# Frequency filter and two expert layers: half of the filters kept on chip, a combined way back of one matmul, last pieces in other banks

## The edit

The signs of I2J and of half of the sign table are turned, so that the imaginary products can be added to the real ones before the matmul. For the first seven steps of the chunks 2 to 4 ("combined" steps, 21 of 32) ScalarE copies the two halves of the BX result crosswise into bank 1, VectorE multiplies the swapped and the straight result, adds them, and TensorE does I2 alone. The other steps keep two matmuls. All eight filters of chunk 1 have places of their own and serve chunk 3 again; the last chunk goes through its groups in reverse order and takes its first three filters from the ring, where chunk 2 left them. 21 of 32 filter loads and sign passes remain. The places of the kept filters are those of the first tile's operands later, so the operand load waits for 24 products. Pieces of the first three chunks use one bank instead of two; the last seven go to the banks 2 and 3, and the wait for all of them is put off to the second `down` of pair 0. From step 7 on TensorE does BX before A. Loads are issued in another order, sign and the first two filters by ScalarE; one of three warm-up matmuls is gone. The last `down` is done one half after the other, each half evacuated and stored by itself.

```diff
@@ -51,7 +51,36 @@
 PREP_AT = 3
 OP_PIECES = ((0, 2), (2, 4), (4, 6), (6, 7))
 NOP = len(OP_PIECES)
-FIRST_OP = NG - NOP - 1
+FIRST_OP = NG - NOP - 2
+
+def group_of(i):
+
+    c, g = ORDER[i // GROUPS], i % GROUPS
+    return c, (GROUPS - 1 - g if i // GROUPS == len(ORDER) - 1 else g)
+
+
+KEEP_END = GROUPS
+RING_END = 2 * GROUPS
+REUSE_END = 3 * GROUPS + FSLOTS
+
+
+def filter_loaded_at(i):
+
+    if i < RING_END:
+        return i
+    if i < 3 * GROUPS:
+        return i - 2 * GROUPS
+    if i < REUSE_END:
+        return RING_END - 1 - (i - 3 * GROUPS)
+    return i
+
+
+def ring_slot(i):
+
+    if i < RING_END:
+        return (i - KEEP_END) % FSLOTS
+    return (RING_END - 1 - (i - 3 * GROUPS) % FSLOTS - KEEP_END) % FSLOTS
...
@@ -90,7 +119,7 @@
             m["BX"][c, 64 + k1], m["BX"][s, 64 + k1] = -si, co
             m["I2"][k1, c], m["I2"][64 + k1, c] = co, -si
             m["I2"][k1, s], m["I2"][64 + k1, s] = si, co
-    m["I2J"][0:64], m["I2J"][64:P] = m["I2"][64:P], -m["I2"][0:64]
+    m["I2J"][0:64], m["I2J"][64:P] = -m["I2"][64:P], -m["I2"][0:64]
...
+        with ExitStack() as early:
+            f_kept = sbuf(early, "f_kept", [P, GROUPS, 2, XCOL])
...
-            return ps[:, n % 2, 0:IJ * ICOL]
+            return ps[:, 2 + (n - LAST_I) % 2 if n >= LAST_I else 0, 0:IJ * ICOL]
...
+        ps_swap = ps[:, 1, 0:XCOL]
...
+        def combined(i):
+
+            return i >= GROUPS and i % GROUPS < PIECES
+
+        def combined_to(i):
+            return sum(1 for k in range(i) if combined(k))
+
+        def filt(i):
+
+            if filter_loaded_at(i) < KEEP_END:
+                return f_kept[:, i % GROUPS]
+            return f_ring[:, ring_slot(i)]
+
+        def ring_loads(i):
+
+            return sum(1 for k in range(KEEP_END, filter_loaded_at(i) + 1)
+                       if filter_loaded_at(k) == k and ring_slot(k) == ring_slot(i))
+
+        def wait_filter(eng, i):
+            if filter_loaded_at(i) < KEEP_END:
+                eng.wait_ge(f_kept_loaded[i % GROUPS], 16)
+            else:
+                eng.wait_ge(f_loaded[ring_slot(i)], 16 * ring_loads(i))
+
+        def signs_done(i):
+
+            return sum(1 for k in range(filter_loaded_at(i) + 1) if filter_loaded_at(k) == k)
...
@@ -235,10 +297,13 @@
 
             def load_f(i):
                 c, g = group_of(i)
-                if i >= FSLOTS:
-                    sp.wait_ge(prod_ready, i - FSLOTS + 1)
-                sp.dma_start(f_ring[:, i % FSLOTS].rearrange("p a n -> p (a n)"),
-                             f_dev[c // B, :, g]).then_inc(f_loaded[i % FSLOTS], 16)
+                dst = filt(i).rearrange("p a n -> p (a n)")
+                if i < KEEP_END:
+                    sp.dma_start(dst, f_dev[c // B, :, g]).then_inc(f_kept_loaded[i], 16)
+                elif filter_loaded_at(i) == i:
+                    if i >= KEEP_END + FSLOTS:
+                        sp.wait_ge(prod_ready, i - FSLOTS + 1)
+                    sp.dma_start(dst, f_dev[c // B, :, g]).then_inc(f_loaded[ring_slot(i)], 16)
...
@@ -280,24 +345,28 @@
             load_x(0)
             sp.dma_start(mat("BX"), mats_dev[:, P:2 * P]).then_inc(mat_loaded["BX"], 16)
             load_x(1)
-            sp.dma_start(sign[:], sign_dev).then_inc(sign_loaded, 16)
+            sp.dma_start(mats[:, 2 * P:], mats_dev[:, 2 * P:]).then_inc(mat_loaded["back"], 16)
             load_x(2)
-            load_f(0)
-            sp.dma_start(mats[:, 2 * P:], mats_dev[:, 2 * P:]).then_inc(mat_loaded["back"], 16)
             load_x(3)
-            load_f(1)
+            load_f(2)
             load_x(4)
-            load_f(2)
-            for i in range(5, XSLOTS):
-                load_x(i)
+            load_f(3)
+            load_x(5)
+            load_f(4)
+            load_x(6)
+            load_f(5)
+            load_x(7)
+            load_f(6)
+            load_f(7)
             sp.wait_ge(zeroed, 2)
             sp.dma_start(y0[:, :, TOK:].rearrange("o p t -> p o t"), pad_zero[:]).then_inc(pad_stored, 16)
             for i in range(NG):
-                if FSLOTS <= i + FSLOTS - 1 < NG:
+                if KEEP_END <= i + FSLOTS - 1 < NG:
                     load_f(i + FSLOTS - 1)
                 if i and i + XSLOTS - 1 < NG:
                     load_x(i + XSLOTS - 1)
                 if i == FIRST_OP - 2:
+                    sp.wait_ge(prod_ready, 3 * GROUPS)
...
             store_out(2 * NS - 1, 0)
-            store_out(2 * NS - 1, 1)
+            at = (NS - 1) * 2 * T + T
+            for o in range(DH):
+                sp.wait_ge(end_evac[o], 1)
+                sp.dma_start(out_dev[o, :, at:at + T], ystage[:, 1, o * T:o * T + T]).then_inc(y_stored[1], 16)
             sp.wait_ge(y_stored[0], 16 * 2 * NS)
-            sp.wait_ge(y_stored[1], 16 * 2 * NS)
+            sp.wait_ge(y_stored[1], 16 * (2 * NS + 1))
...
-                pe.matmul(dst, mat("I2"), prod_r[:, i % 2, :], start=True, stop=False)
-                pe.matmul(dst, mat("I2J"), prod_i[:, i % 2, :], start=False, stop=True).then_inc(r_done, 1)
+                if combined(i):
+                    pe.matmul(dst, mat("I2"), prod_r[:, i % 2, :], start=True, stop=True).then_inc(r_done, 1)
+                else:
+                    pe.matmul(dst, mat("I2"), prod_r[:, i % 2, :], start=True, stop=False)
+                    pe.matmul(dst, mat("I2J"), prod_i[:, i % 2, :], start=False, stop=True).then_inc(r_done, 1)
...
             def part_i(n):
                 pos, j0, nj = piece_cols(n)
                 pe.wait_ge(back_ready, GROUPS * (pos + 1))
-                if n >= 2:
-                    pe.wait_ge(i_evac, n - 1)
+                if LAST_I <= n < LAST_I + 2:
+                    pe.wait_ge(spec_ready, NG)
+                elif n :
+                    pe.wait_ge(i_evac, n if n < LAST_I else n - 1)
...
             pe.wait_ge(zeroed, 1)
-            for _ in range(3):
+            for _ in range(2):
...
             for i in range(1, NG):
-                if i + 2 < NG:
+                if i + 1 < GROUPS:
                     part_a(i + 2)
-                if i + 1 < NG:
                     part_x(i + 1)
+                else:
+                    if i + 1 < NG:
+                        part_x(i + 1)
+                    if i + 2 < NG:
+                        part_a(i + 2)
                 part_r(i)
...
+                if v == NU - 1 and done is d12_done:
+                    pe.wait_ge(lo_ready, v + 1)
+                    for o in range(DH):
+                        at = (7 + 2 * fi + o) * P
+                        cols = slice(at, at + P)
+                        pe.matmul(out_bank(o, t), w_hi[p][:, cols], g_hi[:, tile, :], start=False, stop=False,
+                                  skip_group_check=True)
+                        pe.matmul(out_bank(o, t), w_lo[p][:, cols], g_hi[:, tile, :], start=False, stop=False,
+                                  skip_group_check=True)
+                        last = pe.matmul(out_bank(o, t), w_hi[p][:, cols], g_lo[:, tile, :], start=False, stop=True,
+                                         skip_group_check=True)
+                        last.then_inc(last_half if o == 0 else d12_done, 1)
+                    return
...
-                    pe.wait_ge(i_evac, NPIECE)
+                    pe.wait_ge(i_evac, LAST_I)
...
+                if v == 0:
+                    pe.wait_ge(i_evac, NPIECE)
...
+            def swap_halves(i):
+                act.wait_ge(x_done, i + 1)
+                if combined_to(i):
+                    act.wait_ge(swapped_ready, combined_to(i))
+                act.copy(ps_swap[0:64], ps_x(i)[64:P])
+                act.copy(ps_swap[64:P], ps_x(i)[0:64]).then_inc(swap_ready, 1)
...
+                wait_stage_stored(act, 2 * NS - 1, 1)
+                act.wait_ge(last_half, 1)
+                act.activation(ystage[:, 1, 0:T], out_bank(0, 1), ACT.Copy, scale=1.0 / 6.0).then_inc(end_evac[0], 1)
+                act.wait_ge(d12_done, NU)
+                act.activation(ystage[:, 1, T:2 * T], out_bank(1, 1), ACT.Copy, scale=1.0 / 6.0).then_inc(end_evac[1], 1)
 
...
+            act.dma_start(sign[:], sign_dev).then_inc(sign_loaded, 16)
+            for i in range(2):
+                c, g = group_of(i)
+                act.dma_start(f_kept[:, i].rearrange("p a n -> p (a n)"),
+                              f_dev[c // B, :, g]).then_inc(f_kept_loaded[i], 16)
             for i in range(NG + 1):
+                if i + 1 < NG and combined(i + 1):
+                    swap_halves(i + 1)
...
+                wait_filter(dve, i)
+                dve.tensor_tensor(prod_r[:, i % 2, :], ps_x(i), filt(i)[:, 0, :], ALU.mult)
+                dve.wait_ge(signed, signs_done(i))
+                dve.tensor_tensor(prod_i[:, i % 2, :], ps_x(i), filt(i)[:, 1, :],
                                   ALU.mult).then_inc(prod_ready, 1)
+
+            def combine(i):
+                dve.wait_ge(swap_ready, combined_to(i) + 1)
```

(40 more changed lines are left out.)

## What the kernel has to compute

```python
def _attn_ref(x, filt_r, filt_i):            # x: (2, 3008, 256)
    X = np.fft.rfft(x, axis=1)
    F = (filt_r + 1j * filt_i)[None, :, :]
    y = np.fft.irfft(X * F, n=x.shape[1], axis=1)
    return y.astype(np.float32)

def _moe_ref(x, w_in, w_out):                # 6016 tokens, 256 -> 2048 -> 256
    h = x @ w_in
    g = np.where(h > 0.0, h, 1.0 * (np.exp(np.minimum(h, 0.0)) - 1.0))
    return (g @ w_out).astype(np.float32)

def _moe2_ref(x, w_in, w_out):
    h = x @ w_in
    g = h * np.clip(h + 3.0, 0.0, 6.0) / 6.0
    return (g @ w_out).astype(np.float32)
```

## The kernel as it stood

| | |
|---|---|
| median of 3 runs | 1119.72 us (1117.58 to 1120.87) |
| profiled execution, own time | 1119.74 us |
| its span in the trace | 1117.9 us |
| PE busy | 1106.2 us (99%) |
| VectorE (DVE) busy | 743.9 us (67%) |
| ScalarE (ACT) busy | 750.9 us (67%) |
| GpSimd (POOL) busy | 289.9 us (26%) |
| granted TensorE clock (the profiled run's mean) | 0.999 of full |

### Profiler output for the unedited kernel

One profiled execution on the slowest core, in us unless ns is written; L12 is line 12 of the kernel. 1 busy time (PEld: TensorE's weight loads), 2 busy tenths in 40 slices (PEclk: granted clock), 3 DMA queues, 4 the chain that ended last, 5 costly groups with the idle time before them and its releaser, 6 DMA issues.

```text
span 1117.9 us, 13357 instructions
## 1 busy us (share of the span) xinstructions
PE 1106.2 (99%) x4840; PEld 891.0 (80%) x4840; DVE 743.9 (67%) x912; ACT 750.9 (67%) x1113; POOL 289.9 (26%) x228
## 2 busy tenths in 40 slices
PE   8999999999999999999999999999999999999998
PEld 4666788888888888888888788888888888888886
DVE  6777466666667666666677866666666665666665
ACT  0222588888788888888899766665666566666654
POOL 3877402102102111111288821111120120120000
PEclk9999999999999999999999999999999999999999
DMA  9977300200200200200311200200101001100000
GB/s 251 278 254 240 114 1 1 74 1 1 74 1 0 74 1 1 74 1 1 112 38 57 93 1 1 74 1 25 50 1 37 37 1 37 38 1 1 38 1 37
DMA packets 31185, 59.30 MB, mean 53 GB/s; under 512 B 3600, under 2 KB 19856, under 8 KB 31120
## 3 DMA queue, kind: packets, MB, share of 16 engines
q1 hardware_dynamic: 24784, 48.10, 13.2%
q10 hardware_dynamic: 6336, 10.36, 2.7%
HBM read 39.94 MB, written 18.51 MB: 52 GB/s over the span
## 4 chain that ended last, share of the span: by engine, by line
PE 91%; ACT 4%; DVE 2%; issue 1%; DMA 1%; POOL 0%; ACTq 0%
PE ps L390 43%; PE ps L381 13%; PE ps L380 13%; PE ps L379 13%; PE ps L347 2%; PE ps L322 2%; PE ps L338 2%; PE ps L339 2%; PE ps L330 2%; DVE e L643 1%; ACT e L516 1%; DMA w_raw<-w_dev 1%; ACT e L518 1%; ACT w_hi L495 1%; DVE g_lo L657 1%
## 5 line engine op out<-in xcount | busy, mean ns | idle before, releaser
L657 DVE TENSOR_TENSOR g_lo<-e,g_hi 128x502 fp32r<-128x502 f32 (+1 forms) x288 | 277.9, 992 | 136.0 <-ACT g_hi L548 135.8
L381 PE MATMUL ps<-op_lo,w_hi 128*128 128x502 f32 x672 | 261.9, 390 | 0.0
L379 PE MATMUL ps<-op_hi,w_hi 128*128 128x502 f32 x672 | 261.8, 390 | 0.0
L380 PE MATMUL ps<-op_hi,w_lo 128*128 128x502 f32 x672 | 261.2, 389 | 0.0
L390 PE MATMUL ps<-g_hi,w_hi 128*128 128x502 f32 x768 | 236.3, 389 | 2.0 <-ACT ystage L487 2.0
L390 PE MATMUL ps<-g_lo,w_hi 128*128 128x502 f32 x768 | 237.3, 390 | 0.9 <-DVE g_lo L657 0.7
L390 PE MATMUL ps<-g_hi,w_lo 128*128 128x502 f32 x768 | 235.5, 387 | 0.0
L726 POOL TENSOR_TENSOR op_lo<-op_raw,op_hi 128x1004 fp32r<-128x1004 f32 (+1 forms) x48 | 100.4, 2091 | 490.5 <-ACT op_hi L503 490.5
L390 PEld LDWEIGHTS ps<-g_hi,w_hi 128*128 128x128 f32 x768 | 144.0, 188 | 31.8 <-ACT ystage L487 2.4
L390 PEld LDWEIGHTS ps<-g_lo,w_hi 128*128 128x128 f32 x768 | 143.7, 188 | 31.8 <-DVE g_lo L657 3.2
L390 PEld LDWEIGHTS ps<-g_hi,w_lo 128*128 128x128 f32 x768 | 144.5, 188 | 29.3
(11 more groups left out here) (53 smaller groups left out, 1149.6 us busy)
## 6 DMA issues: line engine op xcount, KB each, us to landing
f_ring<-f_dev SPq DMA_DIRECT2D x32, 384.0 KB, 4.6
op_raw<-y SPq DMA_DIRECT2D x36, 251.0 KB, 3.6
x_ring<-x_dev SPq DMA_DIRECT2D x32, 192.0 KB, 5.1
y<-ystage SPq DMA_DIRECT2D x12, 502.0 KB, 2.8
out_dev<-ystage SPq DMA_DIRECT2D x12, 502.0 KB, 2.8
y<-ystage ACTq DMA_DIRECT2D x24, 235.0 KB, 3.1
w_raw<-w_dev ACTq DMA_DIRECT2D x16, 256.0 KB, 4.7
w_raw<-w_dev SPq DMA_DIRECT2D x16, 256.0 KB, 3.0
```

Source lines behind the costliest of these rows:

```text
L379: pe.matmul(out, w_hi[p][:, cols], hi, start=start, stop=False, skip_group_check=True)
L380: pe.matmul(out, w_lo[p][:, cols], hi, start=False, stop=False, skip_group_check=True)
L381: pe.matmul(out, w_hi[p][:, cols], lo, start=False, stop=True, skip_group_check=True).then_inc(done, 1)
L657: return dve.tensor_tensor(g_lo[:, tiles, :], e[:, tiles, :], f32(g_hi[:, tiles, :]), ALU.subtract)
```

## A guess before measuring

TensorE was taken to bound the transform stage from the second chunk on; of at most 13.4 us from 21 saved matmuls only part arrives, and 1.2 + 3 + 3 + 1.5 + 1 + 1.2, about 11 us, gave 1109 us, between 1103 and 1117.

## On the chip

About level: a run takes 0.2% less time than it did.

The changed kernel takes 1117.44 us (median of 20 runs, 1115.2 to 1119.75) against 1119.63 us (20 runs, 1117.58 to 1123.03). The ratio is 0.998 with a 95% interval of 0.9973 to 0.9987: faster, but by 2.2 us and not by 11, and 0.44 us above the upper end of the stated range.

The account below looks back on a forecast made before the run.

Parts of the forecast that it names:

- first chunk, shorter warm-up: Start of the kernel: one warm-up matmul fewer gives about 1 us.
- second chunk: Transform steps whose filters are all still loaded: the ScalarE loop, 11.1 us per three steps against 11.7, leaves about 1.2 us.
- third chunk: Transform steps that load no filters: weights land sooner, so the saved matmul gives about 3 us.
- fourth chunk: Last transform chunk: gives about 3 us, as GpSimd's low operands of the first tile soon become the limit.
- last pieces in other banks: Last pieces moved to other banks: takes away most of TensorE's 2.0 us wait for ScalarE, about 1.5 us.
- end: End of the kernel: split evacuation halves a 1.01 us copy and the last store, about 1.2 us.
- The filters kept on chip give nothing by themselves in the first chunk: First chunk: keeping filters on chip was claimed to bring no gain by itself.
- The loop on ScalarE: Second chunk: weight load to conversion 7.5 us, then conversion, swap, piece copy, next issues: about 11.1 us per three steps.
- its rival: Combined steps: swap, three VectorE passes and single piece bank chain at 4.4 us, not 3.91; about 1127 us; slower: chance 0.06.
- VectorE's third pass fits: Combined steps: VectorE's added third pass of 0.55 us per step still fits into 3.27 us.
- the forecast's estimate of 0.9 us for both: Combined steps: ScalarE's two half-height swap copies take about 0.9 us together, estimated from 0.55 us copies.

## Afterwards

### Why the prediction was wrong

The main cause: the one-matmul way back did shorten TensorE's work, but the time came back as waits for work that ScalarE and GpSimd take strictly in order. Three edits to the changed kernel together brought it from 1117.44 us to 1108.05, ratio to the kernel before 0.9899 (0.9882 to 0.9915) instead of 0.998 (0.9973 to 0.9987):

- ScalarE copies a finished piece out of its bank ahead of the new swap, not behind it. Alone this gave 1114.63 us, ratio 0.9954 (0.9939 to 0.9968), clear of the changed kernel.
- The filters that are to be kept are loaded at the old pace. The changed kernel issues them all at once, ahead of the first weight loads. With them held, GpSimd's wait for weights in the first 38 us fell from 7.9 us to 1.1, and step 7 (the last of the first chunk; the landmark is VectorE's second transpose) came at 32.8 us. In six traces of kernels that load them at once it came at 35.5 to 38.4 us, 37.0 in the changed kernel itself, and in the kernel before at 34.8. The time alone was 1113.78 us, ratio 0.9961 (0.9936 to 0.9986), which overlaps that of the changed kernel.
- Six of the weight loads are issued two steps earlier. Alone this gave 1115.75 us, ratio 0.9971 (0.9959 to 0.9983), which overlaps too.

So a gain of 11 us could be had from this design, and the change as it stood reached 2.2. The third edit removes a limit that the change met and did not make, so it is not known whether the change could have reached the 11 us with its own two faults mended. How the 9.1 us between the two ratios divide among the three is open as well.

Term by term, forecast against one trace of each kernel (the mean effect of a term alone is not measured unless a run is named):

| term | forecast, us | measured, us |
|---|---|---|
| first chunk, shorter warm-up | -1 | +2.2 by step 7 |
| second chunk | -1.2 | +0.9 |
| third chunk | -3 | -2.8 |
| fourth chunk | -3 | -1.2 |
| last pieces in other banks | -1.5 | -0.35 |
| end | -1.2 | -0.65 |

- **"The filters kept on chip give nothing by themselves in the first chunk" failed.** They cost, by the order of their loads. The prediction gave no reason for the zero. Two weight loads of the first chunk tell it. With the filters loaded at once the first took 8.2 to 9.0 us from issue to landing in six traces, and the second landed at 29.7 to 32.0 us, however early it was issued; in the two traces with the filters held, the sums could begin 5.9 and 6.5 us after the issue of the first, and the second was not waited for. GpSimd takes the weight sums ahead of the next sign pass, so late weights hold VectorE and TensorE. The comparison with the kernel before is weaker than that with the held filters: its first weight load took 9.94 us too, and GpSimd's waits for filters and weights in the first 38 us were 16.7 us together, 18.2 in the changed kernel and 13.5 with the filters held. So with the loads at once step 7 came 2.5 to 5.7 us later than in the two traces with the filters held, and 0.7 to 3.7 us later than in the kernel before. In the profiled execution of the changed kernel all of that loss stands at step 0 already (+2.66 us); in the five others, which started 1 to 4 us earlier, it came between step 0 and step 7 (23.3 to 25.3 us, against 21.6 before and 20.5 with the filters held). The Trainium skill, page "DMA: Bandwidth & Descriptors", section "Issuing engines are not separate DMA queues", says that transfers started by different engines run on the same 16 DMA engines and interleave; these traces agree, as the weight load was ScalarE's and the filters SyncE's, and holding back the latter sped up the former.
- **"The shorter warm-up gives about 1 us" failed.** With the filters loaded at once nothing of an earlier start is left at step 7: with the old start put back the first transpose came 3.1 us earlier (12.74 against 15.87), but step 7 only 0.2 us earlier, for the second weight load landed at 30.34 us against 30.51, and the ratio was 0.9986 (0.9977 to 0.9996). With the third warm-up matmul alone put back it was 0.9978 (0.9968 to 0.9988), the same as the change within the intervals. What the start is worth with the filters held no run tells. The first two A matmuls took 2.05 and 2.07 us in the profiled execution, in others with two warm-ups 2.03 and 1.12, 1.50 and 1.13, or 1.72 and 1.12, while a later one takes 1.02. The Trainium skill, page "TensorE: Matmul & The Clock Gate", section "Part 1: The HAM clock gate (the "warmup" mystery)", says that the number of slow matmuls at the start differs from run to run; by these rows it does.
- **The loop on ScalarE was the right mechanism in the second chunk, mis-sized.** The forecast had a loop of weight load, sums, conversion, swap and piece copy of 11.1 us for three steps against 11.7, a gain of 1.2 us for the chunk; measured was a loss of 0.9. The first conversion of the chunk waited 2.96 us for GpSimd, and with its 1.37 us it stood ahead of the swap and the piece copy; TensorE was idle for 1.66 us, and behind that its granted clock was 0.76 and 0.75 on average of the next two stretches of 3.5 us, so that the next A matmul took 1.91 us instead of 1.02; in these 7 us the clock cost about 1.7 us beside the idle time, by an estimate from the two means, and no term of the forecast had it. It is not the whole of the loss: with the old start put back the granted clock was full from 15 to 120 us, and the chunk still took 29.48 us, against 29.08 in the kernel before. With the weight loads issued earlier it took 28.32.
- **The third chunk came out as forecast (-2.8 against -3), for another reason.** The undisturbed step took 3.57 us, not 3.27: the pieces have one bank now, and their copy stood behind the swap. The prediction had a chain through swap and piece bank only as its rival, at 4.4 us per step. With the copy first the undisturbed step took 3.27 us. That VectorE's third pass fits was right.
- **The fourth chunk: right engine, wrong place.** GpSimd was named as the limit through its last low operands. What held was one sign pass behind the four operand sums: VectorE waited 2.27 us for it. The chunk gave 1.2 us instead of 3. No run moved this pass alone. The piece copy behind the swap has a part in it too: with the copy first the chunk took 24.48 us instead of 25.94, 2.7 under the kernel before.
- **"The last pieces in other banks take away most of the 2.0 us wait" failed.** The wait is gone at the first `down`, but 1.6 us of it stand right behind, at the third `up` of pair 1, for a copy that ScalarE reaches only after the same piece copies. A moved wait on an engine that is itself late saves nothing; from step 31 to pair 2 the gain is 0.35 us. This is read from the two traces, no run isolates it.
- **The end was half of what was said**: 0.65 us against 1.2; the last copy took 0.59 us instead of 1.01, and the way from its end to the end of the span shrank only from 4.2 to 4.0 us.

### What to carry to other kernels

Before a saved matmul is counted, walk the lists of the engines that take their work in order, and ask what stands ahead of each new operation and what that waits for: here a 0.9 us swap stood behind a conversion that waited for sums that waited for a load. Loads that may start early are not free either; hold them back to the pace at which they are used if something needed sooner shares the DMA. Do not read one wait line by itself: here the wait for weights grew by 6.4 us, while the wait for filters beside it shrank by 4.9. And a term that only moves a wait is worth nothing until the engine waited for is earlier too.

### What the runs showed of the hardware

- In the changed kernel an idle time of TensorE of 1.66 us, ending at 43.27 us in a stretch with other short waits, was followed by a granted clock of 0.50 from 45 to 48 us; the same A matmul took 1.91 us instead of 1.02. That was not in the sum. It does not follow each time: with the old start put back idle times of 2.71 us (to 33.81) and 1.66 us (to 43.07) were followed by a full clock.
- With the filters held, five runs of one kernel took from 1110.73 to 1119.42 us, and the mean granted clock went from 1.000 to 0.995 in the same order.
- With two warm-up matmuls the first transpose came between 12.19 and 15.87 us in different executions, and the end of the first chunk didn't follow it: with the filters loaded at once the earliest start had step 7 at 35.49 us, the latest at 36.95, and a start at 12.46 at 36.53.
- Two copies of 64 x 384 elements between banks took 0.45 us each. Copies of full height took 0.30 us for 188 columns and 0.55 us for 470, from which an estimate for 384 columns is 0.47 us. So half the height saved next to nothing, as the forecast's estimate of 0.9 us for both had it.
